# Attention, gated MLP and routed experts on one core: an earlier and denser preparation of q and k, and a staggered top-k search

### Which function is being tuned?

```python
scores = scale * np.matmul(q, k.transpose(0, 1, 3, 2))      # 4 x 8 heads, 576 x 576, head_dim 64
kth = np.partition(scores, -top_k, axis=-1)[..., -top_k:-top_k + 1]   # top_k = 32
scores = np.where(scores >= kth, scores, -1000000000.0)
attn = np.exp(scores - scores.max(-1, keepdims=True))
attn = attn / (attn.sum(-1, keepdims=True) + 1e-09)
x = (attn @ v) as (2304, 512)
x = ((x @ w_a) * (x @ w_b)) @ w_out                          # d_ff = 1536
expert_idx = np.argmax(x @ w_gate, axis=1)                   # 8 experts, 1024 wide
out[mask_e] = gate_w * (np.maximum(x[mask_e] @ w1[e], 0.0) @ w2[e])
```

### Which lines change?

The lags are shorter, so the MLP of the first chunk stands in slot 24 and the pipeline has 153 slots after the first one in place of 156. VectorE searches tile `s` in two slots: rounds 0 and 1 in slot `s`, rounds 2 and 3 in slot `s + 1`, alternating with those of the tile before; before, two tiles were searched together in every second slot. GpSimd's loop goes by one slot in place of two.

The first pairs of heads have a second buffer for raw q and k and three more buffers for parts, both laid over the space of `wo`; q of pair 0 is issued from ScalarE's queue; the first five groups go to banks of `mB`; the k groups come before the q groups, and the first load of a unit waits for four of the five groups. Weight pieces stand in slots 4 to 22, the first two loads of `wo` come after the first chunk's attention has started all its tiles. The groups of pairs 4 to 15 stand two in a slot, in slots 9 to 38; before, those of pairs 4 to 7 stood one in a slot in slots 10 to 29 and those of pairs 8 to 15 in slots 37 to 143. Pairs from 4 on share one raw buffer.

```diff
-LAG_EXP, LAG_TURN, LAG_V, LAG_REC, LAG_NORM, LAG_X = 4, 5, 6, 6, 9, 10
+LAG_NEG, LAG_EXP, LAG_TURN, LAG_V, LAG_REC, LAG_NORM, LAG_X = 2, 3, 4, 5, 5, 7, 7
-POOL_BEHIND, HIDDEN_BEHIND, DVE_BEHIND = 3, 2, 1
+POOL_BEHIND, HIDDEN_BEHIND = 2, 1
+REST_GROUP = 2
+EARLY_PAIRS = 4
...
-    early = {1: (0, 0, 1, 1, 2), 2: (3, 3, 4, 4, 5), 3: (6, 6, 7, 7, 8)}
+    early = {1: (0, 0, 1, 1, 2), 2: (2, 3, 3, 4, 4), 3: (5, 6, 6, 7, 8)}
...
-            elif pair < 8:
-                at = 10 + (pair - 4) * PREP_GROUPS + t
             else:
-                at = 36 * (pair // 4 - 1) + 1 + ((pair % 4) * PREP_GROUPS + t) * 7 // 4
+                at = 9 + ((pair - 4) * PREP_GROUPS + t) // 2
...
-        pieces[1 + w * 22 // 32].append(w)
+        pieces[4 + w * 19 // 32].append(w)
...
+        early_part = wo_flat[:, 0:3 * 4 * P].rearrange("p (j k c) -> p j k c", j=3, k=2)
+        early_raw = wo_flat[:, 12 * P:12 * P + 4 * KT * D].rearrange("p (a c) -> p a c", a=2)
...
+            return mB[:, g % 3, 0:2 * P] if g < PREP_GROUPS else tB[:, QK_AT:QK_AT + 2 * P]
...
+            def load_raw(pair, kinds=(0, 1)):
+                if pair >= 2:
+                    last = pair - 2 if pair <= EARLY_PAIRS else pair - 1
+                    sp.wait_ge(qk_turned, (last + 1) * PREP_GROUPS)
+                for kind in kinds:
+                    load_half(sp, pair, kind)
...
+            RAW_AFTER = {(1, 0): 2, (1, PREP_GROUPS - 1): 3, (2, PREP_GROUPS - 1): 4}
+            for pair in range(EARLY_PAIRS, B * HEAD_PAIRS - 1):
+                RAW_AFTER[pair, PREP_GROUPS - 1] = pair + 1
...
-            for s in range(0, NT, 2):
-                follow(s)
-                for i in range(TOP_K // 8):
-                    rounds = [search(s + u, i) for u in range(2)]
...
+            for s in range(SLOTS + 1):
+                rounds = [search(s - i // 2, i) if 0 <= s - i // 2 < NT else None for i in range(TOP_K // 8)]
+                for i in range(2):
+                    for r in (rounds[i], rounds[i + 2]):
+                        if r:
+                            r[0]()
+                    if rounds[i]:
+                        rounds[i][1]()
+                    if i == 0 and rounds[2]:
+                        rounds[2][1]()
                 follow(s)
...
                 if t == 0:
-                    pe.wait_ge(raw_in, 128 * (pair + 1))
-                if g > 0:
+                    pe.wait_ge(raw_in[early(pair)], raw_count(pair))
+                if pair == 0 and g >= 3:
+                    pe.wait_ge(qk_copied, 2 * (g - 2))
+                elif pair > 0:
                     pe.wait_ge(qk_copied, 2 * g)
```

More of the change, by code:

```diff
@@ L192, in program @@
         yrow = sb1("yrow", [P, 2, DM])
-        qraw = sb1("qraw", [P, KT, 2 * D])
-        kraw = sb1("kraw", [P, KT, 2 * D])
+        qkraw = sb1("qkraw", [P, 2, KT * 2 * D])
         qk_full = sb1("qk_full", [P, 2, 2 * P])
@@ L276, in program, with turned_at @@
         QK_AT, MIX_AT, X_AT = KT * P, (KT + 2) * P, 2 * P
-        raw_in, wg_in, ew_in, zero_out = sem("raw_in"), sem("wg_in"), sem("ew_in"), sem("zero_out")
+        def turned_at(g):
+            return mB[:, g % 3, 0:2 * P] if g < PREP_GROUPS else tB[:, QK_AT:QK_AT + 2 * P]
+        wg_in, ew_in, zero_out = sem("wg_in"), sem("ew_in"), sem("zero_out")
+        raw_in = [sem(f"raw_in{j}") for j in range(2)]
         unit_in = [sem(f"unit_in{j}") for j in range(2)]
@@ L283, in program @@
         piece_in = [sem(f"piece_in{j}") for j in range(STAGES)]
-        part_out = [sem(f"part_out{j}") for j in range(2)]
+        part_out = [sem(f"part_out{j}") for j in range(5)]
         ident_steps, ident_set, pool_set = sem("ident_steps"), sem("ident_set"), sem("pool_set")
@@ L332, in unit_count, with early, raw_of, raw_count @@
             return 16 * sum(6 if x.mixed else 4 for x in UNITS[:u + 1] if x.no % 2 == u % 2)
+        def early(pair):
+            return pair < EARLY_PAIRS and pair % 2 == 1
+        def raw_of(pair):
+            return early_raw if early(pair) else qkraw
+        def raw_count(pair):
+            return 128 * sum(early(x) == early(pair) for x in range(pair + 1))
+        def part_no(g):
+            return g % 3 if g < EARLY_PAIRS * PREP_GROUPS else 3 + g % 2
+        def part_of(g):
+            return early_part[:, g % 3] if part_no(g) < 3 else qk_part[:, g % 2]
         def part_count(g):
-            return 16 * sum(2 if x % PREP_GROUPS == PREP_GROUPS - 1 else 1 for x in range(g % 2, g + 1, 2))
+            return 16 * sum(2 if x % PREP_GROUPS == REST_GROUP else 1 for x in range(g + 1) if part_no(x) == part_no(g))
+        def part_before(g):
+            return max((x for x in range(g) if part_no(x) == part_no(g)), default=None)
         def last_unit(s):
             return max((u.no for u in UNITS if u.first + u.tiles - 1 + LAG_X <= s), default=-1)
[L342 to L346, removed]
+        def wait_parts(eng, pair, groups):
+            for g in range(pair * PREP_GROUPS, pair * PREP_GROUPS + groups):
+                eng.wait_ge(part_out[part_no(g)], part_count(g))
+        def load_half(eng, pair, kind):
+            src, form = ((kh, "(p i) d -> p i d"), (qh, "(i p) d -> p i d"))[kind]
+            dst = raw_of(pair)
+            for a in range(2):
+                eng.dma_start(dst[:, kind, 0:MAIN * 2 * D].rearrange("p (i d) -> p i d", i=MAIN)[:, :, a * D:(a + 1) * D],
+                              src[2 * pair + a, 0:MAIN * P, :].rearrange(form, i=MAIN)
+                              ).then_inc(raw_in[early(pair)], 16)
+                eng.dma_start(dst[0:REST, kind, MAIN * 2 * D + a * D:MAIN * 2 * D + (a + 1) * D],
+                              src[2 * pair + a, MAIN * P:S, :]).then_inc(raw_in[early(pair)], 16)
         block = ctx.enter_context(nc.Block())
@@ L366, in store_parts @@
                 sp.wait_ge(qk_low, g + 1)
-                kind, cols = 2 * (t // 2), slice(t % 2 * 2 * P, (t % 2 + 1) * 2 * P)
-                if t < PREP_GROUPS - 1:
+                if t != REST_GROUP:
+                    kind, at = (2, t) if t < REST_GROUP else (0, t - REST_GROUP - 1)
+                    cols = slice(at * 2 * P, (at + 1) * 2 * P)
                     sp.dma_start(qk_dram[pair, kind:kind + 2, :, cols].rearrange("k p c -> p k c"),
-                                 qk_part[:, g % 2, :, :].bitcast(F32)).then_inc(part_out[g % 2], 16)
+                                 part_of(g).bitcast(F32)).then_inc(part_out[part_no(g)], 16)
                 else:
-                    for kind in (0, 2):
-                        c = kind // 2 * REST
+                    for kind in (2, 0):
+                        c = 0 if kind else REST
                         sp.dma_start(qk_dram[pair, kind:kind + 2, :, MAIN * P:S].rearrange("k p c -> p k c"),
-                                     qk_part[:, g % 2, :, c:c + REST].bitcast(F32)).then_inc(part_out[g % 2], 16)
+                                     part_of(g)[:, :, c:c + REST].bitcast(F32)).then_inc(part_out[part_no(g)], 16)
+            RAW_AFTER = {(1, 0): 2, (1, PREP_GROUPS - 1): 3, (2, PREP_GROUPS - 1): 4}
+            for pair in range(EARLY_PAIRS, B * HEAD_PAIRS - 1):
+                RAW_AFTER[pair, PREP_GROUPS - 1] = pair + 1
             def load_unit(u):
                 x, j = UNITS[u], u % 2
-                wait_parts(sp, x.pair)
+                wait_parts(sp, x.pair, PREP_GROUPS if x.mixed else PREP_GROUPS - 1)
                 if u >= 2:
@@ L431, in load_expert @@
                              w2[e].rearrange("(k p) n -> p k n", p=P)).then_inc(ew_in, 16)
-            load_raw(0)
+            load_raw(0, (0,))
+            load_raw(1)
             for t in range(PREP_GROUPS):
                 store_parts(0, t)
[L436 to L442, removed]
+                if t == PREP_GROUPS - 2:
+                    load_unit(0)
             sp.dma_start(rows_dram[0:1, :].rearrange("o (a c) -> (o a) c", c=REST),
                          q_half[0:DM // REST, 0, 0, REST:P].bitcast(F32)).then_inc(zero_out, 16)
-            for n in range(2):
-                load_wo(n)
             for s in range(SLOTS + 1):
                 for pair, t in PREP_AT[s]:
-                    if t == PREP_GROUPS - 1 and pair + 1 < B * HEAD_PAIRS:
-                        load_raw(pair + 1)
+                    if (pair, t) in RAW_AFTER:
+                        load_raw(RAW_AFTER[pair, t])
                     store_parts(pair, t)
-                    if t == PREP_GROUPS - 1 and pair < HEAD_PAIRS:
+                    if t == PREP_GROUPS - 2 and pair < HEAD_PAIRS:
                         load_unit(pair)
@@ L457, in _ @@
                         load_unit(u + 1)
[L458 to L461, removed]
+                if s - 1 in UNIT_OF_START:
+                    load_v(UNIT_OF_START[s - 1].no)
+                if s == 2:
+                    for w in range(STAGES):
+                        load_piece(w)
+                if s == CHUNK_END[0]:
```

(61 more changed lines are left out.)

15 lines of the change are left out of this document (3 added, 12 removed).

### Where does the old version spend its time?

The page is one execution under the profiler, slowest core; times in us unless marked ns, Lnnn a source line. Parts: engine busy times, 40 slices in busy tenths (PEclk is TensorE's granted clock), DMA queues, the critical chain, the costliest instruction groups (busy, mean ns, idle before and its releaser), DMA issues.

```text
span 1493.3 us, 23189 instructions
## 1 busy us (share of the span) xinstructions
PE 1279.3 (86%) x7892; PEld 1147.2 (77%) x7892; DVE 861.2 (58%) x1617; ACT 671.2 (45%) x1576; POOL 797.2 (53%) x610
## 2 busy tenths in 40 slices
PE   1256669999988999997999999999956999898897
PEld 1245559989977999986999997997955778777686
DVE  0558667987756898674898888710262422244400
ACT  1335446665544665553666664642202333232232
POOL 1457656766643775553675565450205655565632
PEclk9997568999999999999999999999968999999999
DMA  6646534255344436434326324206044044434000
GB/s 151 184 113 160 128 93 116 43 139 141 90 124 110 104 97 168 91 89 127 98 50 148 73 60 111 56 1 212 25 149 161 30 149 152 150 143 146 26 16 10
DMA packets 213359, 158.03 MB, mean 106 GB/s; under 512 B 101693, under 2 KB 187709, under 8 KB 213248
## 3 DMA queue, kind: packets, MB, share of 16 engines
q1 hardware_dynamic: 206624, 140.57, 35.8%
q0 software_dynamic: 4000, 11.28, 2.2%
q10 hardware_dynamic: 2624, 4.72, 0.9%
HBM read 128.20 MB, written 30.15 MB: 106 GB/s over the span
## 4 chain that ended last, share of the span: by engine, by line
PE 60%; issue 12%; POOL 10%; DMA 7%; SPq 4%; ACT 4%; DVE 3%; ACTq 0%; POOLq 0%; DVEq 0%
PE mB L1086 19%; PE mB L1099 9%; PE oB L1032 7%; PE sB L1165 7%; PE mB L1165 6%; PE tB L1046 4%; PE sB L1016 3%; POOL score L519 3%; POOL h2T_lo L604 2%; DMA wo<-in_moe_w_out_dram 2%; POOL keep L514 2%; DMA qk_dram<-qk_part 2%; DVE e_lo L699 1%; DMA rows_dram<-yrow 1%; POOL qk_part L499 1%
## 5 line engine op out<-in xcount | busy, mean ns | idle before, releaser
L519 POOL TENSOR_TENSOR score<-score,keep 128x576 f32<-128x576 f32 x144 | 185.1, 1285 | 361.0 <-ACT score L934 360.3
L514 POOL TENSOR_SCALAR keep<-score,top 128x576 bf16<-128x576 f32 x144 | 247.1, 1722 | 0.0
L663 DVE MAX8 top<-score 128x8 f32<-128x576 f32 x144 | 107.3, 751 | 227.5 <-ACT score L916 227.3
L1086 PE MATMUL mB<-x_hi,w_hi 128*128 128x256 f32 (+1 forms) x768 | 236.0, 307 | 0.1
L1086 PE MATMUL mB<-x_lo,w_hi 128*128 128x256 f32 (+1 forms) x768 | 229.3, 299 | 0.0
L1086 PE MATMUL mB<-x_hi,w_lo 128*128 128x256 f32 (+1 forms) x768 | 229.2, 298 | 0.0
L667 DVE MATCH_REPLACE8 work<-top,work 128x576 f32<-128x576 f32 x288 | 211.7, 743 | 0.0
L1099 PE MATMUL mB<-hT,wo 128*128 128x256 f32 (+1 forms) x768 | 199.2, 413 | 12.1 <-DMA wo<-in_moe_w_out_dram 12.0
L1032 PE MATMUL oB<-vsb,pT 128*128 128x65 f32 (+1 forms) x1440 | 198.1, 289 | 7.0 <-ACT xT L853 5.7
L663 DVE MAX8 top<-work 128x8 f32<-128x576 f32 x288 | 202.7, 745 | 0.0
L1032 PEld LDWEIGHTS oB<-vsb,pT 128*128 128x128 f32 x1440 | 191.3, 208 | 13.0 <-issue 11.5
(11 more groups left out here) (143 smaller groups left out, 2309.5 us busy)
## 6 DMA issues: line engine op xcount, KB each, us to landing
e_raw<-in_moe_w_dram SPq DMA_DIRECT2D x16, 2048.0 KB, 12.3
wo<-in_moe_w_out_dram SPq DMA_DIRECT2D x32, 768.0 KB, 5.1
k_both<-qk_dram SPq DMA_DIRECT2D x64, 288.0 KB, 4.5
qk_dram<-qk_part SPq DMA_DIRECT2D x64, 256.0 KB, 2.2
q_twice<-qk_dram SPq DMA_DIRECT2D x64, 256.0 KB, 5.3
vsb<-in_v_dram SPq DMA_DIRECT2D x64, 128.0 KB, 2.6
kraw<-in_k_dram SPq DMA_DIRECT2D x32, 128.0 KB, 2.5
qraw<-in_q_dram SPq DMA_DIRECT2D x32, 128.0 KB, 2.4
```

Source lines behind the costliest of these rows:

```text
L514: pool.tensor_scalar(keep[:, n % 2, :], score[:, n % RING, :], top[:, n % RING, TOP_K - 1:TOP_K], None, ALU.is_ge).then_inc(kept, 1)
L519: pool.tensor_tensor(score[:, n % RING, :], score[:, n % RING, :], keep[:, n % 2, :], ALU.mult).then_inc(masked, 1)
L663: dve.max(best8, src).then_inc(steps, 1)
L1086: ins = pe.matmul(dst[:, 0:n], ww[:, w, kk, at], x[:, kk, 0:n], start=i == 0, stop=i == 3 * KD - 1)
```

### How fast was the old version?

| what | value |
|---|---|
| median of 3 runs | 1496.31 us (1493.02 to 1498.11) |
| the profiled execution, its own time | 1495.08 us |
| span of the profiled execution | 1493.3 us |
| PE busy over the span | 1279.3 us (86%) |
| DVE, ACT, POOL busy over the span | 861.2, 671.2, 797.2 us |
| PE busy from 0 to 225 us | 109.5 us |
| PE busy from 225 to 1050 us | 789.9 us |
| PE busy from 1050 to 1493 us | 379.9 us |

### What was predicted before the run?

Attention alone bounds the time until MLP starts, then a nearly always busy TensorE to about 1050 us. Terms -46 + 22 + 18 - 7 + 7 - 9 = -15, leaned to -20, gave 1476 us, 8 in 10 between 1452 and 1496.

### Did it help?

Slower: a run takes 5.2% more time than it did.

The changed kernel takes 1574.99 us, the median of four runs (1570.01 to 1578.34), against 1497.21 us of the kernel before on the same chips. The ratio is 1.0519, with a 95% interval from 1.0481 to 1.0558: slower by 5.2%, where 1476 us had been forecast.

What follows compares the result with a forecast made beforehand.

Steps and rivals of the forecast that it cites:

- The terms that charge for the density: Pair boundaries cost 15 us before MLP, 22 in slots 24 to 38; second groups' copy waits 18, less 7 returned.
- The beginning: Before the first MLP matmul: first scores near 21 us, MLP three slots sooner, starting at 190 us, minus 46.
- the price of a slot by the work in it: Slots 9 to 23, two preparation groups each: GpSimd's work was added up to about 6.8 us a slot, 102 in all.
- how many raw waits there are: Same-slot pair boundaries: three before MLP at some 5 us net each, three in slots 24 to 38 at about 7.5.
- The way to be slower: Raw and store-buffer waits 10 us per boundary, slots 9 to 38; beginning gains only 20, full stretch loses 30: 1506; slower 0.12.
- What was given back in the full stretch: From MLP's start, TensorE nearly always busy: boundaries +22, copy waits +18 less 7, attention less done +7, fewer groups -9.

### Why was the prediction wrong?

The forecast was 1476 us, with 8 chances in 10 between 1452 and 1496; 1575.0 us was measured. The change has a part that gains and a part that loses. The gain was seen about rightly. The terms that charge for the density, 15 and 22 us for raw waits and 18 less 7 for the second group of a slot, come to 48 us; 153 were measured. 69 of the 99 us between forecast and result lie ahead of the first MLP matmul.

**The main cause.** Packing two preparation groups of q and k into each slot from 9 to 38 costs 153 us: with only these slots put back as they were, the changed kernel took 1421.7 us in place of 1575.0. The same packing in the otherwise unchanged kernel before cost 143 us. It costs time because two resources are too few for that density, a single buffer for raw q and k and two buffers for parts on their way to DRAM. With a second raw buffer the kernel took 1532.2 us, with four part buffers 1550.5, with both 1457.2: 118 of the 153 us were the two together, and each alone gave only 43 and 24, since the wait that remains covers the other.

**The beginning: right in kind.** The forecast put the first scores at 21 us; they came at 22.5. It put the start of MLP at 190 us; in the changed kernel it came at 259. With a second raw buffer and four part buffers, and the groups as dense, it came at 198.8. With the groups spread it came at 177.4, and that version was 78 us faster than the kernel before, 41 us of it by the shorter lags. Of the 69 us between 190 and 259, 45 arose in slots 9 to 23, which the forecast had priced at 117 us, 102 and three boundaries of 5, and which lasted 162; 11 arose earlier (slot 9 began at 83.6 us, not 73), and 13 in slot 24 itself, ahead of its MLP matmuls.

**The step that failed first: the price of a slot by the work in it.** "Slots 9 to 23 carry two preparation groups: GpSimd has keep 1.72, a mask of about 1.3, two low parts of 0.69 ... so about 6.8 us a slot" adds up GpSimd's work. (With the 1.6 us of weight pieces its terms make 6.0, not 6.8.) The work was seen rightly: GpSimd was busy for 88.7 us in these 15 slots, 5.9 each. But the slots lasted 10.8 us each, and GpSimd, the busiest engine there, was busy for 55% of them. Besides the raw waits, what holds such a slot is a ring through GpSimd, SyncE's store queue, ScalarE and TensorE: GpSimd makes the mask (`keep`) and the low part, the store goes and lands, ScalarE copies into the freed buffer, the second group is transposed and copied, then come the exponential and the masking, and the next keep. It was 9.2 us once round in the trace with the second raw buffer. It is closed by two things that could be read in the code: a copy of group g waits for the store of group g - 2, which with two groups a slot is the slot before; and ScalarE's exponential stands behind the copies. Either one opened it: four part buffers took 75 us off (1532.2 to 1457.2), the exponential ahead of the copies took 43 off (to 1489.1), and both gave no more than the buffers alone (1463.3). With a second raw buffer alone slots 9 to 23 still lasted 144.5 us; with four part buffers as well, 109.4, near the 102 of the forecast. So a sum of work held once the buffers sufficed.

**The step that failed second: how many raw waits there are.** The forecast counted three boundaries of two pairs ahead of MLP, at 5 us net each, and three in it, at 7.5 each, those where one pair ends and the next begins in one slot; where the next begins a slot later it charged nothing. TensorE waited for raw data at all 11 boundaries, 92.1 us in all: 56.3 us at the six that were counted, for which the forecast had 37.5, and 35.8 at the five that were put at nothing. What it missed there is where SyncE stands: the loads are behind a store in its queue that waits for GpSimd's low part, and GpSimd comes to that behind a keep and the hidden product. At one such boundary the buffer had been free for 6.6 us when the load went. With only the loads put ahead of that store the kernel took 1543.1 us, 32 less, and the raw waits at those five fell to 13.6 us. With one group in a slot but this single buffer it still took 1500.5 us, 79 more than with the groups spread, and 53 of these were raw waits.

**The way to be slower was named, and its size was not.** Raw waits and store waits at every boundary were the forecast's strongest way to be slower, at 1506 us. That mechanism is the one that ruled, but it was priced by the boundary at 10 us. From slot 9 to slot 38 the changed kernel took 328.6 us, against 171.0 with the groups spread (5.9 a slot): the 11 slots with a raw wait lasted 16.5 us each, and the other 18, which that price left out, 8.2.

**What was given back in the full stretch** was forecast at 31 us (22 + 18 - 7 + 7 - 9). From the first MLP matmul to the end the changed kernel needs 1309.2 us and the kernel before 1256.8, 52 more. From 259 to 423 us TensorE's raw waits are 38.7 us in 5 times, where the forecast had 22 in 3; its waits for ScalarE's copy of the group just turned are 13.7, where it had 18.

**What stays open.** With both buffers and dense groups 35 us are left to the spread version (1457.2 against 1421.7). In its trace TensorE waits 35.3 us, from 75 to 420 us, for ScalarE's copy of the group just turned, a wait that hardly occurs when a slot has one group. The sizes fit; no run took that wait away. What the search over two slots and the earlier loads give of the 78 us was not taken apart either; only the lags had a run. Nor was TensorE's clock taken apart: in the windows from 225 to 375 us it was granted 0.73 and 0.77, where the kernel before had 0.94 and 1.00, and the same 7892 matmuls were busy for 1295.5 us in place of 1249.5 in the spread version. So up to 46 of the 153 us may be matmuls stretched by the lower clock, within the sums above and not beside them; no run shows how many.

### What carries over to other kernels?

When work of a side pipeline is moved closer together, first draw each ring: how many buffers it has, how long one goes from being filled to being free, through every engine's and the DMA issuer's order, and how many uses of it now fall into one slot. The sum of busy times says only how long a slot must be at least; here it was put at 6.8 us, and the slots lasted 10.8. Waits in series hide one another, so a cure that gives little alone (24 and 43 us) isn't refuted until it has been tried with the other (118).

### What did the runs show of the hardware?

TensorE's clock fell behind a wait. In one slot of the changed kernel TensorE stood still for 6.71 us for raw data (granted clock 0.84 over these). From 312.3 to 320.3 us the granted clock was then 0.50, while it worked for 7.3 of the 8 us; from 320.4 us on it was 1.00. The MLP matmuls with 256 columns start 0.21 us apart at first (317.73, 317.94) and 0.12 us apart later in the slot (320.57, 320.69); these are the two levels of 1.2 and 2.4 GHz.

```profile
312.30 0.69 PE L1041 MATMUL tB<-ident,qkraw 128*128 128x128 f32 x2 [6.71 <-DMA qkraw<-in_q_dram]
...
317.73 0.41 PE L1135 MATMUL mB<-x_hi,w_lo 128*128 128x256 f32 x1
317.94 0.41 PE L1135 MATMUL mB<-x_hi,w_hi 128*128 128x256 f32 x1
...
320.57 0.28 PE L1135 MATMUL mB<-x_lo,w_hi 128*128 128x256 f32 x1
320.69 0.28 PE L1135 MATMUL mB<-x_hi,w_lo 128*128 128x256 f32 x1
```

The Trainium skill, page "TensorE: Matmul & The Clock Gate", section "Part 1: The HAM clock gate (the "warmup" mystery)", says that this activity gate passes either half or all of the clock pulses, and nothing between. The spacings here agree; the 0.73 of a window of 75 us is then a mean over both.

Issuing is work for SyncE as well: eight loads, four of 128 KB and four of 16 KB, took 5.0 us of its queue, 0.52 to 0.65 us each, and the last landed 2.0 us after its issue.
